# The order of wide and narrow matmuls within a down projection

### What is the reference?

```python
# attention, per batch and head
proj = np.einsum('bhsd,df->bhsf', x, w_phi)
proj = proj - np.max(np.abs(proj), axis=-1, keepdims=True)
phi = np.concatenate([np.exp(proj), np.exp(-proj)], axis=-1)   # of q and of k
kv = np.einsum('bhsf,bhsd->bhfd', k_p, v)
...
# feed-forward layer 1 (ELU) and layer 2 (hard swish)
h = x @ w_in
g = np.where(h > 0.0, h, np.exp(np.minimum(h, 0.0)) - 1.0)     # layer 1
g = h * np.clip(h + 3.0, 0.0, 6.0) / 6.0                       # layer 2
out = g @ w_out
```

### Which lines change?

The loop over the two pieces becomes the outermost one, and the pieces are sorted by width, so that in each down part the six matmuls of 512 columns come first and then the six of 256. The flags, the weights, the operands and the number of matmuls are the same, and the part's semaphore is raised by its last matmul as before.

```diff
                 cols = slice(k * P, (k + 1) * P)
-                for r in range(2):
-                    for m, (s, g) in enumerate(((1, g_hi), (0, g_hi), (0, g_lo))):
-                        for n, (at, piece) in enumerate(out_pieces(k)):
+                wide_first = sorted(enumerate(out_pieces(k)), key=lambda piece: piece[1][1].start - piece[1][1].stop)
+                for n, (at, piece) in wide_first:
+                    for r in range(2):
+                        for m, (s, g) in enumerate(((1, g_hi), (0, g_hi), (0, g_lo))):
                             opens = not (k % 2 == 1 and n == 0)
                             last = nc.tensor.matmul(out_ps[:, at:at + piece.stop - piece.start],
                                                     d_ring[:, q % RING, s, r, cols], g[:, q % 2, r, piece],
```

### What did one profiled run look like?

One profiled execution on the slowest core, in us unless ns is written; L12 is line 12 of the kernel. 1 busy time (PEld: TensorE's weight loads), 2 busy tenths in 40 slices (PEclk: granted clock), 3 DMA queues, 4 the chain that ended last, 5 costly groups with the idle time before them and its releaser, 6 DMA issues.

```text
span 991.8 us, 15784 instructions
## 1 busy us (share of the span) xinstructions
PE 984.3 (99%) x6354; PEld 928.6 (94%) x6354; DVE 533.4 (54%) x642; ACT 412.6 (42%) x557; POOL 85.1 (9%) x68
## 2 busy tenths in 40 slices
PE   9999999999999999999999999999999999999998
PEld 9999999999999999999999999999999999999997
DVE  5666666665767734346343576666644335433332
ACT  4344445545453632325233355535543234333322
POOL 2222175550000000000000000000000000000000
PEclk9999999999999999999999999999999999999999
DMA  4222222165666675545354435665974653636311
GB/s 123 67 64 69 72 72 58 55 218 195 233 244 247 242 306 203 192 158 227 132 225 153 166 138 190 245 254 202 340 285 173 241 215 136 233 136 278 139 64 63
DMA packets 43557, 174.98 MB, mean 176 GB/s; under 512 B 21360, under 2 KB 21488, under 8 KB 31216
## 3 DMA queue, kind: packets, MB, share of 16 engines
q1 hardware_dynamic: 43360, 174.11, 47.0%
q10 hardware_dynamic: 144, 0.13, 0.0%
HBM read 123.37 MB, written 50.86 MB: 176 GB/s over the span
## 4 chain that ended last, share of the span: by engine, by line
PE 95%; DVE 2%; ACT 1%; DMA 1%; SPq 0%; issue 0%; POOL 0%; DVEq 0%; ACTq 0%; POOLq 0%
PE out_ps L1104 40%; PE up_ps L1078 35%; PE kv_ps L1014 7%; PE qn_ps L1037 6%; PE proj_ps L985 5%; PE qn_ps L1026 1%; PE qn_ps L1047 1%; DMA qk_raw<-qk 1%; PE qn_ps L1162 1%; ACT g_hi L577 0%; DVE g_lo L861 0%; SPq L312 0%; ACT xo_hi L534 0%; SPq L304 0%; ACT qT_phi L506 0%
## 5 line engine op out<-in xcount | busy, mean ns | idle before, releaser
L1078 PE MATMUL up_ps<-xo_hi,w_ring 128*128 128x384 f32 x1344 | 374.9, 336 | 0.8 <-DVE h_up L888 0.3
L1104 PE MATMUL out_ps<-g_hi,d_ring 128*128 128x512 f32 (+1 forms) x1536 | 333.3, 339 | 0.0
L1104 PEld LDWEIGHTS out_ps<-g_hi,d_ring 128*128 128x128 f32 x1536 | 252.0, 188 | 26.6
L1078 PEld LDWEIGHTS up_ps<-xo_hi,w_ring 128*128 128x128 f32 x1344 | 246.1, 188 | 6.8 <-issue 2.2
L1078 PE MATMUL up_ps<-xo_lo,w_ring 128*128 128x384 f32 x672 | 225.9, 336 | 0.0
L1104 PE MATMUL out_ps<-g_lo,d_ring 128*128 128x512 f32 (+1 forms) x768 | 197.7, 339 | 0.0
L584 ACT ACTIVATE taps<-up_ps 128x384 f32<-128x384 f32 x144 | 70.7, 491 | 199.0 <-PE up_ps L1078 198.0
L1104 PEld LDWEIGHTS out_ps<-g_lo,d_ring 128*128 128x128 f32 x768 | 131.6, 189 | 18.0
L1078 PEld LDWEIGHTS up_ps<-xo_lo,w_ring 128*128 128x128 f32 x672 | 126.3, 188 | 3.8
L861 DVE TENSOR_TENSOR g_lo<-t_up,g_hi 128x1536 fp32r<-128x1536 f32 x48 | 84.4, 1758 | 48.9 <-ACT g_hi L577 48.9
L888 DVE TENSOR_TENSOR h_up<-taps,up_ps 128x384 f32<-128x384 f32 x48 | 26.6, 554 | 119.9 <-PE up_ps L1078 119.8
(11 more groups left out here) (89 smaller groups left out, 887.7 us busy)
## 6 DMA issues: line engine op xcount, KB each, us to landing
w_ring<-up_split SPq DMA_DIRECT2D x32, 1792.0 KB, 8.0
d_ring<-down_split SPq DMA_DIRECT2D x32, 1024.0 KB, 8.0
up_split<-w_ring SPq DMA_DIRECT2D x16, 1792.0 KB, 6.7
down_split<-d_ring SPq DMA_DIRECT2D x16, 1024.0 KB, 9.0
qk_raw<-qk SPq DMA_DIRECT2D x32, 288.0 KB, 4.2
w_raw<-w_up SPq DMA_DIRECT2D x16, 512.0 KB, 8.9
d_raw<-w_down SPq DMA_DIRECT2D x16, 512.0 KB, 6.9
v_ones<-v SPq DMA_DIRECT2D x32, 145.0 KB
```

The costliest lines, as they stand in the source:

```text
L1078: last = nc.tensor.matmul(up_ps[:, bank, 0:HALF], w_ring[:, q % RING, s, cols], o[:, b, k, :], start=(first and m == 0), stop=(m == 5), sk ...
L1104: last = nc.tensor.matmul(out_ps[:, at:at + piece.stop - piece.start], d_ring[:, q % RING, s, r, cols], g[:, q % 2, r, piece], start=(i == ...
```

### What were the times without the change?

| what | value |
|---|---|
| median of 3 runs | 992.62 us (992.39 to 992.9) |
| the profiled execution | 993.62 us, span 991.8 us |
| TensorE matmul busy | 984.3 us, 99%, 6354 instructions |
| TensorE weight load busy | 928.6 us, 94%, 6354 instructions |
| VectorE busy | 533.4 us, 54% |
| ScalarE busy | 412.6 us, 42% |
| granted TensorE clock | 1.00 throughout |
| TensorE's waits from 300 to 986 us | 0.3 us in total, for VectorE |
| the chain that ended last | TensorE 95%: the down line L1104 40%, the up line L1078 35% |

### What happened to the run time?

Faster: a run takes 0.84% less time than it did.

The changed kernel takes 984.4 us (984.24 to 984.69, 4 runs) against 992.76 us before (4 runs). The ratio is 0.9916, with a 95% interval from 0.9901 to 0.9932: 8.4 us faster, where 992.7 us (991.2 to 995.0) had been forecast.

What follows compares the result with a forecast made beforehand. TensorE's matmul spacing was taken to bound the kernel. Each down part stays 6 x 230 + 6 x 124 ns = 2.12 us, so 192 parts move by nothing: 992.7 us, between 991.2 and 995.0 us.

Steps and rivals of the forecast that it cites:

- What bounds the kernel: TensorE, busy 984.3 of 991.8 us, bounds the kernel where the change acts; only the spacing of its matmuls matters.
- The alternation costs the same as even widths: Down parts: a wide and a narrow matmul take 0.353 us, twice the 0.177 us of a 384-column product matmul.
- The projection's 119 ns for 256 columns: Projection row cited: twelve steps of 256 columns, 0.119 us each, weights of 116 columns, narrow matmuls following narrow ones.
- A narrow matmul behind a narrow one costs no more: Down parts: a weight load, every 115 ns behind 96-column matmuls, fits behind a narrow matmul of 124 ns.
- the rival of 131 ns and 1001 us: Down parts: narrow steps grow with weight columns to 131 ns, 8 us over 192 parts; slower by over 0.2%: 0.15.

### Why was the prediction wrong?

**What bounds the kernel: right.** Only the spacing of TensorE's matmuls could move the time. Its busy time fell by 8.6 us with the same 6354 matmuls and loads, at full clock, and in the layers its waits did not shrink.

**"The alternation costs the same as even widths": the step that failed.** The forecast took a product of six matmuls of 384 columns (1.06 us, 177 ns each) as the yardstick, saw that a wide and a narrow matmul together took twice that, and concluded a cost of some 17 ns for each matmul beside its columns, whatever the order: 230 ns for a wide one, 124 ns for a narrow one, 2.12 us for a part. But the equality was chance, for both sides of it were slow. The same trace has products of twelve such matmuls in 2083 to 2106 ns, 174 to 176 ns each, and after the change the product of six takes 1.05 us. And the order does count. In groups a part took 2.07 us, with 227 ns for a wide matmul and 113 to 120 ns for a narrow one; in turn the wide ones took 228 to 241 ns. A whole step of the changed kernel takes 15.600 us: 14.4 us for its 34,560 columns and 13.3 ns for each of 90 matmuls. Before, the rest was 15.5 ns for each. A pair of a wide and a narrow one took 351 to 354 ns in turn and takes 345 ns in groups, and there are 1152 of them. The projection's 119 ns for 256 columns, some 12 ns beside the columns (with weights of 116 columns), stood in the forecast itself and spoke against 17. The forecast gave a gain a chance of 0.08 and named no way to it.

**"A narrow matmul behind a narrow one costs no more": right.** They come every 113 to 120 ns, where 124 had been worked out; the rival of 131 ns and 1001 us did not occur.

**The main cause** is that wide and narrow matmuls in turn take TensorE longer than the same matmuls in groups: 2108 to 2122 ns for a part in turn, 2072 ns in groups, and in sum a little more in the products behind the parts, 0.178 us in a step on the mean and 8.5 us in 48 steps. The wide ones carry it, at 228 to 241 ns in place of 227. With the part cut into three pieces of equal width, pieces in turn and in groups took 996.27 and 996.19 us, so neither the changing bank nor repeated weights cost by themselves; wide matmuls that change the bank each time kept their 227 ns. Narrow ones first gave 985.38 us, so it is the grouping and not the end of the part.

**What stays open** is what in TensorE makes it so. One candidate is that a narrow matmul is too short to hide the load of the next weights. The runs leave it undecided. With weights of 96 columns in place of 128 the order was worth only 1.9 us (989.63 in turn, 987.73 in groups), and with the narrow matmuls widened to 384 columns nothing (1051.5 in turn, 1052.69 in groups), as this candidate would have it. But all four kernels were 5 to 12 us slower than it would have them, and with 512 and 384 columns in turn a part took 2.43 us instead of 2.40 with no short matmul in it. A price for every change of width does not explain it either: with 512 and 384 in groups the kernel was no faster but 1.2 us slower, because the second group and the products behind it ran late. And no run took the widths in turn with new weights for each matmul, so it is not shown that the repeated weights have no part in it.

The Trainium skill, page "TensorE: Matmul & The Clock Gate", section "Back-to-back issue gap", gives N / 2.4 + 2.5 ns for an isolated matmul at full clock, 216 ns at 512 columns. No run here has a matmul without a load before it, so the traces do not test this; in their stream of loads and matmuls the best settled run is 227 ns, 13.3 ns beside the columns.

### What carries over to other kernels?

Where TensorE has no waits, compare the start-to-start time of whole steps with the columns at the granted clock, and take the cost per matmul from a long run of one width, not from one short neighbour of the stretch in question: the same matmul took 174 ns in one place of the trace and 176 in another, and that was the size of the effect. Put matmuls of equal width together and measure both orders: here it was worth 0.84%, with 512 and 384 columns nothing. Keep other work between products that wait for their bank: merging two down parts made the changed kernel 54 us slower (1038.01 us).

### What did the runs show that was not expected?

The rest beside the columns came in units. In each of these kernels a step's median is, to within a nanosecond, its columns' time plus a multiple of 6.67 ns (16 columns' time at 2.4 GHz): 1200 ns or 90 times 13.33 in the changed kernel, 1393 before, 1227 with narrow ones first, 1467 with three pieces, 1360 and 1400 with 512 and 384. No run shows why.

Weights of 96 columns in place of 128 shortened the load from 189 to 161 ns and did not make the grouped kernel faster: 987.73 us against 984.4 us. The Trainium skill, page "TensorE: Matmul & The Clock Gate", section "LDWEIGHTS (loading the stationary operand)", puts a load at its columns divided by 1.2 in ns. The traces agree with the slope (28 ns for 32 columns, 0.88 ns each, against 0.83). Their recorded length does not agree: 189 ns at 128 columns, of which the page's rule would make 107 ns.
